# A stacked product for the fifth tile of h, a constant tile for the tiny sum, and a new plan for block 1

## The edit

It has four parts. First, the fifth HN tile takes w_tok2's last 64 token columns, high and low, as one 128-column stationary operand (GpSimd copies the low ones beside the high ones once): four matmuls give high by (high, low) in rows 0 to 63 and low by (high, low) in rows 64 to 127, and VectorE adds x and the two halves in three operations. Before, it was six matmuls, one more that added x, and one copy. Second, the 1e-9 is added from a constant tile. Third, block 1 has a new plan, with the turn of tile 4 a group later. Fourth, `turn_u` comes before `turn` in a group, and PE also waits for the last earlier user of a whole bank from another group of side jobs.

```diff
-    PLAN_1 = {1: "SC.0 SC.1", 6: "PV.0 SC.2", 8: "PV.1 SC.3", 10: "PV.2 SC.4", 14: "PV.3 PV.4",
-              15: "M.0", 16: "M.1", 17: "HN.0 HN.1", 18: "HN.2 HN.3", 19: "HN.4"}
+    PLAN_1 = {1: "SC.0 SC.1", 6: "PV.0 SC.2", 8: "PV.1 SC.3", 10: "SC.4", 11: "PV.2", 14: "PV.3", 15: "PV.4",
+              16: "M.0 M.1", 17: "HN.0 HN.1", 18: "HN.2 HN.3", 19: "HN.4"}
...
-    TURNS_P_1 = {6: 0, 7: 1, 10: 2, 13: 3, 14: 4}
+    TURNS_P_1 = {6: 0, 7: 1, 10: 2, 13: 3, 15: 4}
...
+            pool.wait_ge(wlo, WL_TOK)
+            nc.gpsimd.tensor_copy(t2h[:, :, S:S + REM], t2l[:, :, KS * P:S]).then_inc(t2_stacked, 1)
...
-                nc.vector.tensor_scalar(sums, sums, 1e-9, None, ALU.add).then_inc(sum_eps, 1)
+                nc.vector.tensor_tensor(sums, sums, tiny[0:n, :], ALU.add).then_inc(sum_eps, 1)
...
                 if t == KS:
-                    nc.vector.tensor_copy(u_rem[REM:P, :], bank[REM:P, :]).then_inc(sum_x, 1)
+                    nc.vector.tensor_tensor(rem_spare[REM:P, :], bank[0:REM, :], x_rem[0:REM, :].bitcast(F32),
+                                            ALU.add).then_inc(rem_sum, 1)
+                    nc.vector.tensor_tensor(u_rem[REM:P, :], bank[REM:P, :], x_rem[REM:P, :].bitcast(F32),
+                                            ALU.add).then_inc(sum_x, 1)
+                    dve.wait_ge(rem_sum, b - 1)
+                    dve.wait_ge(sum_x, (b - 1) * NT)
+                    nc.vector.tensor_tensor(u_rem[REM:P, :], u_rem[REM:P, :], rem_spare[REM:P, :], ALU.add).then_inc(u_ready, 1)
...
+                    for part, b, c in turned_at(j, g):
+                        turn_u(part, b, c)
                     turns = (TURNS_0, TURNS_1, TURNS)[min(j, 2)]
                     if j < B - 1 and g in turns and j + turns[g][0] < B:
                         turn(j + turns[g][0], turns[g][1])
-                    for part, b, c in turned_at(j, g):
-                        turn_u(part, b, c)
...
             def token_down_natural(t, bank):
-                ts = slice(t * P, (t + 1) * P) if t < KS else slice(S - P, S)
+                if t == KS:
+
+                    for n, x in enumerate((mh, ml)):
+                        for k_ in range(KT):
+                            last = nc.tensor.matmul(bank, t2h[:, k_, KS * P:S + REM], x[:, k_, :], start=(n + k_ == 0),
+                                                    stop=(n == 1 and k_ == KT - 1))
+                    return last
+                ts = slice(t * P, (t + 1) * P)
...
-                if t == KS:
-                    last = nc.tensor.matmul(bank, stack_r[:, :], x_rem[:, :], start=False, stop=True)
...
             def users_before(job):
...
+                for n in BANKS[job]:
+                    earlier = [other for other in in_bank[n][:in_bank[n].index(job)] if full_no[other] != full_no[job]]
+                    if earlier and earlier[-1] not in found:
+                        found.append(earlier[-1])
```

More of the change, by code:

```diff
@@ L171, in build @@
     in_half = {(n, half): [job for job in SEQ if (n, half) in halves(job)] for n in range(8) for half in "sv"}
+    in_bank = {n: [job for job in SEQ if n in BANKS[job]] for n in range(8)}
     full_no, with_scores, last_values = dict(number), {}, {}
@@ L210, in build @@
         srec, at = place("srec", [P, 2, H], F32, at)
+        tiny, at = place("tiny", [P, H], F32, at)
         bn, at = place("bn", [P, 2 * NT, 6], F32, at)
@@ L233, in build @@
         xh, at = place("xh", [P, KS, C], F32R, at)
+        rem_spare, _ = place("rem_spare", [P, C], F32, at)
         xl, at = place("xl", [P, KS, C], F32R, at)
@@ L244, in build @@
         t1rem_l, at = place("t1rem_l", [P, T1], F32R, at)
-        t2h, at = place("t2h", [P, KT, S], F32R, at)
+        t2h, at = place("t2h", [P, KT, S + REM], F32R, at)
         t2l_raw, _ = place("t2l_raw", [P, KT, S], F32, at)
@@ L358, in build @@
         ident_ready = sem("ident_ready")
+        tiny_ready = sem("tiny_ready")
         ident_r_ready = sem("ident_r_ready")
         whi = sem("whi")
+        t2_stacked = sem("t2_stacked")
         whi_pool = sem("whi_pool")
@@ L376, in build @@
         sum_x = sem("sum_x")
+        rem_sum = sem("rem_sum")
         u_ready = sem("u_ready")
@@ L427, in build @@
         W_FIRST = [(t1h[:, :, :], t1l_raw[:, :, :], t1l[:, :, :]), (t1rem_h[:, :], t1rem_raw[:, :], t1rem_l[:, :]),
-                   (t2h[:, :, :], t2l_raw[:, :, :], t2l[:, :, :])]
+                   (t2h[:, :, 0:S], t2l_raw[:, :, :], t2l[:, :, :])]
         WL_TOK = len(W_FIRST)
@@ L660, in u_out @@
             def u_out(b, t):
+                sp.wait_ge(u_ready, (b - 2) * NT + t + 1)
                 if t < KS:
-                    sp.wait_ge(u_ready, (b - 2) * KS + t + 1)
                     sp.dma_start(u_dram[b, t * P:(t + 1) * P, :], x_nat[:, t, :]).then_inc(u_stored[t], DMA)
                 else:
-                    sp.wait_ge(sum_x, (b - 1) * NT)
                     sp.dma_start(u_dram[b, KS * P:S, :], u_rem[REM:P, :]).then_inc(u_stored[t], DMA)
@@ L1196, in split_x2 @@
                 low(x2l[:, c, cols], x2l_raw[:, c, cols], x2h[:, c, cols]).then_inc(x2_lo, 1)
+            nc.vector.memset(tiny[:, :], 1e-9).then_inc(tiny_ready, 1)
+            dve.wait_ge(tiny_ready, 1)
             for kind, b, t in PRO_DVE:
@@ L1413, in token_down_natural @@
             def token_down_natural(t, bank):
-                ts = slice(t * P, (t + 1) * P) if t < KS else slice(S - P, S)
+                if t == KS:
[5 more added lines that the diff above has]
+                ts = slice(t * P, (t + 1) * P)
                 for k_ in range(KT):
                     for e, (w, x) in enumerate(three(t2h[:, k_, ts], t2l[:, k_, ts], mh[:, k_, :], ml[:, k_, :])):
-                        last = nc.tensor.matmul(bank, w, x, start=(k_ == 0 and e == 0),
-                                                stop=(t < KS and k_ == KT - 1 and e == 2))
-                if t == KS:
-                    last = nc.tensor.matmul(bank, stack_r[:, :], x_rem[:, :], start=False, stop=True)
+                        last = nc.tensor.matmul(bank, w, x, start=(k_ == 0 and e == 0), stop=(k_ == KT - 1 and e == 2))
                 return last
@@ L1482, in side_job @@
                         pe.wait_ge(part_lo, parts["M", b, KT - 1])
+                    if t == KS:
+                        pe.wait_ge(t2_stacked, 1)
                     last = token_down_natural(t, bank)
```

## What the kernel has to compute

```python
# attention in chunks of 64 tokens: q, k, v are (8, 8, 576, 64)
scores = scale * np.matmul(q_c, k_c.transpose(0, 1, 2, 4, 3))
scores = scores - np.max(scores, axis=-1, keepdims=True)
attn = np.exp(scores)
attn = attn / (np.sum(attn, axis=-1, keepdims=True) + 1e-09)
x = np.matmul(attn, v_c)                    # laid out as (8, 576, 512)
# first mixer: tokens (576 -> 256 -> 576), then channels (512 -> 1536 -> 512)
xt = x.transpose(0, 2, 1)
h = np.maximum(xt @ w_tok1, 0.0) @ w_tok2
u = x + h.transpose(0, 2, 1)
h2 = np.maximum(u @ w_ch1, 0.0) @ w_ch2
x = u + h2
# second mixer: w_in (512 -> 1024), layer norm of one half, w_spatial over tokens, gate, w_out
```

## Baseline

| what | before |
|---|---|
| median of 3 runs | 1212.78 us (1212.44 to 1213.66) |
| the profiled execution: its time, its span | 1213.17 us, 1211.4 us |
| PE busy | 1190.9 us, 98% of the span |
| DVE busy | 604.3 us, 50% |
| ACT busy | 316.6 us, 26% |
| POOL busy | 300.2 us, 25% |
| PE in the chain that ended last | 96% |
| granted PE clock | full speed in every slice |

### One profiled run, no edit

How to read it: one execution, slowest core, us unless ns; L and a number is a source line. 1 busy time by engine, 2 the same in 40 slices (tenths; PEclk the granted TensorE clock), 3 DMA queues, 4 the chain that set the end, 5 groups by cost and what they waited for, 6 DMA issues and landing times.

```text
span 1211.4 us, 20301 instructions
## 1 busy us (share of the span) xinstructions
PE 1190.9 (98%) x7898; PEld 1017.2 (84%) x7898; DVE 604.3 (50%) x1272; ACT 316.6 (26%) x615; POOL 300.2 (25%) x415
## 2 busy tenths in 40 slices
PE   6999999999999999999999999999999999999998
PEld 5877877788888888888888888889989988998997
DVE  5364463763754754746643251165634643562552
ACT  5442111121220221221221121134323332442422
POOL 4572143451542441632603051040000000000000
PEclk9999999999999999999999999999999999999999
DMA  9563153563563552643601811211110210201001
GB/s 235 121 127 69 48 118 73 124 146 69 113 138 90 124 119 67 155 98 81 154 11 44 194 38 35 77 37 53 62 44 1 79 70 9 79 36 44 1 10 70
DMA packets 260767, 98.79 MB, mean 82 GB/s; under 512 B 227968, under 2 KB 238208, under 8 KB 260672
## 3 DMA queue, kind: packets, MB, share of 16 engines
q1 hardware_dynamic: 195104, 66.49, 22.4%
q0 software_dynamic: 12192, 24.99, 7.4%
q10 hardware_dynamic: 53376, 6.02, 3.5%
HBM read 64.36 MB, written 33.03 MB: 80 GB/s over the span
## 4 chain that ended last, share of the span: by engine, by line
PE 96%; DVE 1%; ACT 1%; issue 0%; DMA 0%; ACTq 0%; POOL 0%; SPq 0%; DVEq 0%
PE acc L1520 24%; PE hid L1505 24%; PE acc L1368 16%; PE hid L1368 9%; PE side L1368 9%; PE side L1417 3%; PE side L1377 3%; PE side L1469 2%; PE side L1453 1%; PE hid L1377 1%; PE side L1410 1%; PE side L1396 0%; DMA k_pro<-in_k 0%; PE acc L1442 0%; PE side L1382 0%
## 5 line engine op out<-in xcount | busy, mean ns | idle before, releaser
L1122 DVE SCALAR_TENSOR_TENSOR hidl<-hid,hidh 128x512 fp32r<-128x512 f32 x108 | 74.2, 687 | 199.6 <-ACT hidh L899 199.6
L1520 PE MATMUL acc<-hidh,w2h 128*128 128x512 f32 x432 | 170.7, 395 | 0.1
L1520 PE MATMUL acc<-hidh,w2l 128*128 128x512 f32 x432 | 168.3, 390 | 0.0
L1520 PE MATMUL acc<-hidl,w2h 128*128 128x512 f32 x432 | 168.3, 390 | 0.0
L899 ACT ACTIVATE hidh<-hid 128x512 fp32r<-128x512 f32 x108 | 64.6, 598 | 368.2 <-PE hid L1505 365.5
L1505 PE MATMUL hid<-uh_a,w1h 128*128 128x512 f32 x240 | 95.0, 396 | 2.2 <-DVE ul_a L1119 2.2
L1520 PEld LDWEIGHTS acc<-hidh,w2h 128*128 128x128 f32 x432 | 81.1, 188 | 18.1 <-DVE hidl L1122 0.8
L1520 PEld LDWEIGHTS acc<-hidh,w2l 128*128 128x128 f32 x432 | 81.1, 188 | 17.1
L1520 PEld LDWEIGHTS acc<-hidl,w2h 128*128 128x128 f32 x432 | 81.1, 188 | 16.2
L1505 PE MATMUL hid<-uh_a,w1l 128*128 128x512 f32 x240 | 93.6, 390 | 0.0
L1505 PE MATMUL hid<-ul_a,w1h 128*128 128x512 f32 x240 | 93.5, 389 | 0.0
(11 more groups left out here) (317 smaller groups left out, 2687.0 us busy)
## 6 DMA issues: line engine op xcount, KB each, us to landing
x2l_raw<-x_scratch SPq DMA_DIRECT2D x32, 256.0 KB, 4.9
out<-out_tile SPq DMA_DIRECT2D x32, 256.0 KB, 2.0
vn<-in_v POOLq DMA_DIRECT2D x126, 64.0 KB, 2.5
kn<-in_k SPq DMA_DIRECT2D x448, 16.0 KB, 2.1
p_scratch<-prob POOLq DMA_DIRECT2D x24, 256.0 KB, 2.8
prob<-p_scratch POOLq DMA_DIRECT2D x96, 64.0 KB, 2.7
u_scratch<-x_nat SPq DMA_DIRECT2D x24, 256.0 KB, 2.1
qn<-in_q ACTq DMA_DIRECT2D x324, 16.0 KB, 2.2
```

The costliest lines, as they stand in the source:

```text
L1122: return nc.vector.scalar_tensor_tensor(lo, src, 0.0, hi.bitcast(F32), op0=ALU.max, op1=ALU.subtract)
L1520: last = nc.tensor.matmul(acc[:, c, :], w, x, start=(f == 0 and e == 0), stop=(f == KF - 1 and e == len(ops) - 1))
```

## Measured

Run time went down by 0.51%.

| | before | after |
|---|---|---|
| median, 6 runs each | 1213.39 us (1212.44 to 1215.9) | 1206.76 us (1206.46 to 1211.08) |
| ratio | | 0.9949, 95% interval 0.9937 to 0.9962 |
| profiled execution: its time, its span | [given ahead of the prediction] | 1211.08 us, 1209.2 us |
| PE busy | | 1189.3 us |
| DVE busy | | 610.8 us |

The profiled execution of the changed kernel is the slowest of its six; the other five took 1206.46 to 1206.99 us. Where it lost 4 us is told at the end; that lies ahead of all that the change touches on PE, so the two traces are compared from the second PV job of block 1 on.

The account below looks back on a forecast made before the run. PE, busy 98% of the span, was taken to bound the kernel wherever the change acts. Matmuls 4.1 + waits 2.5 + turn order 0.1 - large/small changes 0.3 = 6.4 us less: 1206.4 us, range 1204.8 to 1208.8 us.

Parts of the forecast that it names:

- PE bounds the kernel: Six batches' fifth HN tiles: three of seven matmuls fewer, 0.68 us a tile, shorten the run one for one, 4.1 us.
- The two VectorE operations more per batch: Two more 64-row operations per batch on half-idle VectorE; nothing on PE waits for that sum within the group.
- the two stalls: Block 1: PE's waits before PV.2 (1.26 us) and PV.4 (1.27 us) should vanish with jobs one group later, 2.5 us.
- the price of two more changes between large and small matmuls: Block 1's new plan: two more places where PE changes between large and 64x64 matmuls, allowed 0.3 us.
- The wait for ul_a: Around the start of block 2: PE's 2.2 us wait moves forward and stays, perhaps 0.1 us shorter by turn order.
- The strongest way to the other side: Bank waits, later block 1 jobs and extra VectorE operations cost about 1 us in each of six batches; near 1213 us.
- the bank waits: Added PE waits on jobs a whole group apart should find their semaphore reached, though PV.2 behind SC.4 is tight.
- The constant tile: Adding the 1e-9 from a constant tile changes nothing on PE.

Follow-up runs that it names:

- the stacked product alone: Kernel before with only the fifth HN tile's four matmuls and three VectorE operations in place of seven and one; 1209.62 us, ratio 0.9958.

## Looking back

### Why the prediction was right, and which terms were off

The forecast was 1206.4 us, in 1204.8 to 1208.8 us; the kernel took 1206.76 us, 6.6 us less than the 1213.39 us before. The main cause is TensorE's own queue: 18 matmuls of 512 columns fewer, 4.1 us, on an engine that hardly waits in that part of the run, and two stalls of that engine removed from block 1, 2.1 us net.

**PE bounds the kernel, so a matmul less is 0.227 us less.** Right, and it is the larger part. Seven matmuls per fifth tile took 1.58 us and four take 0.91 us; of the three that are gone, two went because high and low columns share a matmul, and one because VectorE now adds x. With the stacked product alone, the run from the second PV job of block 1 to the last matmul got 4.35 us shorter against the 4.1 us that 18 x 0.227 gives, and with three matmuls per tile put back into the changed kernel it got 3.76 us longer, 4.1 us without a 0.3 us wait that only the changed kernel's trace has. The spacing, not a matmul's own 0.39 us in the trace, is the price: 18 x 0.39 would have been 7.0 us. The Trainium skill, in "TensorE: Matmul & The Clock Gate", section "Back-to-back issue gap", gives about 216 ns between isolated matmuls of 512 columns and about 131 ns sustained with weight loads. This trace, a weight load with every matmul and float32r operands, shows 227 ns at the full granted clock, near the first and not the second.

**The two VectorE operations more per batch cost nothing.** Right. VectorE's busy time rose from 604.3 to 610.8 us, and with the stacked product alone PE's wait for the u tile at the start of block 2 stayed 1.62 us.

**The new plan of block 1 takes away the two stalls, less the price of changing between large and small matmuls.** Right in sum, with both terms too small. The waits were put at 2.5 us and the price of two more changes between large and small matmuls at 0.3 us, 2.2 us together; with the plan alone the run from the second PV job of block 1 to the last matmul got 2.20 us shorter, 2.13 us of it in block 1. By the distance between starts the stalls were 1.33 us (PV.2) and 1.45 us (PV.4: 1.96 us behind PV.3 where 0.51 us is usual), 2.8 us together; the profile's idle time, 1.26 and 1.27 us, starts from a modelled end of the matmul before. The 0.3 us stood on no row: a pair of small jobs costs 1.29 us between large matmuls and the two apart 1.64 us, so two pairs taken apart cost 0.7 us. That leaves 2.1 us. That the errors of the two terms nearly cancel is luck. What PE stood for was VectorE's turn of the tile's probabilities: PV.2 and PV.4 started 0.11 and 0.09 us after it ended, and in the changed kernel it ends 2.5 and 1.7 us ahead of them.

**The wait for ul_a moves forward with PE and stays.** Right. ul_a is the low part of u that block 2 reads; the longest wait for it read 1.62 us before, 1.62 us with the plan alone and 1.62 us with the stacked product alone. The order of the turns took 0.29 us from it, where 0.1 us was forecast: with that order and the constant tile alone it read 1.33 us. In the kernel before, VectorE turned kn and qn, then u, then waited 0.17 us for ScalarE's high part; now it turns u first, and the turns of kn and qn fill that time.

**The strongest way to the other side, about 1 us of new waits in each batch, did not come.** The changed kernel's trace has one new wait, 0.32 us before a PV job of batch 7, which the trace with three matmuls put back does not have; with the bank waits and the plan alone the run from the start of block 2 to the last matmul was 969.63 us against 969.70 us, so the bank waits are met before PE comes to them.

The whole, from the second PV job of block 1 on: 4.1 for the matmuls, 2.1 for the plan, 0.3 for the order, less 0.3 for the one new wait, is 6.2 us; the traces show 6.18 us. The forecast was 6.4 us, taken from 1212.78 us, the median of the first three runs; the medians of six runs differ by 6.6 us. So the 0.4 us between the forecast and the measured time lies within the scatter of the runs, and that it is so small is in part luck: the order gave 0.2 us more than forecast, the plan 0.1 us less, and the new wait took 0.3 us that the forecast did not have.

**The constant tile.** The runs show nothing on PE that is owed to it, as forecast, though it was tried only together with the order of the turns. The addition on 128x8 elements took 0.17 us in nearly all its forty calls in either form, and once, in block 0, 2.3 us. The kernel before (duration in ns, shortest, median, longest), then the changed one with GpSimd beside it:

```profile
L1104 DVE TENSOR_SCALAR ssum<-ssum x40: 163/172/2322, 16.3 to 606.1; 128x8 f32<-128x8 f32 x32, 64x8 f32<-64x8 f32 x8
```

```profile
L1112 DVE TENSOR_TENSOR ssum<-ssum,tiny x40: 157/167/2301, 15.7 to 604.6; 128x8 f32<-128x8 f32 x32, 64x8 f32<-64x8 f32 x8
...
78.53 2.35 POOL L799 TENSOR_TENSOR w2l<-w2l_raw,w2h 128x1024 fp32r<-128x1024 f32 x1
78.60 2.30 DVE L1112 TENSOR_TENSOR ssum<-ssum,tiny 128x8 f32<-128x8 f32 x1
```

The slow one starts 0.07 us after a GpSimd subtraction of 2.35 us and ends with it. The Trainium skill, in "SBUF — State Buffer", section "SBUF: two separate sides", says that VectorE and GpSimd hold one pair of ports by an exclusive lock, and that VectorE asks for it with a two-port mode or with two inputs from SBUF against a GpSimd operation that reads SBUF. The trace agrees for the second form, which has two inputs from SBUF: it was held 2.30 us. The first form, with one input, was held 2.32 us; by that rule it would need the two-port mode, which no view here shows.

### What to carry to other kernels

Where TensorE's queue has no gaps, price a change by the distance between starts of like matmuls, and count matmuls: two products that share the moving operand and use half the columns of the array each can go side by side as one. Move a small job one group later when the trace shows the engine standing before it, but charge each pair taken apart 0.35 us. Where the profile puts a wait down to "issue", look at what ended just before the wait did on the other engines: here it was VectorE's turn, 0.1 us earlier each time. When gains are near 0.2%, compare distances between the same two starts in two traces, since whole runs scattered by more than that: the 32 executions of the kernel before spread over 0.6%.

### What the runs showed of the hardware

One execution of the changed kernel took 4 us longer than the other five, and its trace shows two places. Windows of its trace (stretch, busy us of PE, PEld, DVE, ACT, POOL, then the granted clock, DMA share and GB/s):

```profile
17.50:20.00 2.50, 1.83 (x39) 1.30 (x36) 2.34 (x5) 1.46 (x3) 0.00 (x0) 0.56 1.09 285
20.00:22.50 2.50, 2.50 (x30) 2.17 (x34) 2.09 (x5) 1.89 (x5) 0.00 (x0) 0.50 1.17 267
...
80.00:82.50 2.50, 0.00 (x0) 0.00 (x0) 2.43 (x5) 0.86 (x2) 0.88 (x1) 1.00 0.29 42
82.50:85.00 2.50, 2.43 (x8) 2.17 (x9) 1.76 (x3) 2.10 (x3) 1.75 (x1) 0.53 0.14 20
```

From 80.0 to 82.5 us PE had no work at all, waiting for xl (the low part of x), and the granted clock behind it fell to 0.53, the 1.2 GHz level, for about 3.4 us. With the stacked product alone the same came in block 0: a wait of 2.65 us for xl, clock 0.50 behind it. In the four other traces that wait was 1.40 to 1.45 us and the clock stayed at 1.00. Around 20 us the clock of this execution was at 0.50 too, for some 10 us, behind short waits of the prologue. Why is open: in the trace with three matmuls put back PE was busy 3.84 of the 7.5 us from 12.5 to 20.0 us, no more than the 4.12 us here, and its clock stayed at 1.00.

In both traces with the longer wait in block 0, ScalarE's issue of six loads of q ahead of it took longer (4.18 and 4.00 us) than in the four others (2.73 to 2.78 us). The kernel before, then the changed one:

```profile
69.15 2.78 ACTq L945 DMA_DIRECT2D qn<-in_q  x6
```

```profile
70.26 4.18 ACTq L953 DMA_DIRECT2D qn<-in_q  x6
```

ScalarE's next hidden tile started 0.1 us after the last of these issues in both, at 72.03 and 74.54 us. That is 2.51 us later in the changed kernel's trace, 1.11 us of it already there when the issues began and 1.40 us from the issues; PE's wait for xl ended 2.49 us later (82.57 for 80.08), 8 us behind the issues. So 1.4 us more in the DMA issues of ScalarE was followed by a wait of PE twice as long and then by the lower clock. This is read from the order and the distances of the rows; no run changed the issues. Why they took longer is open. The trace with three matmuls put back, which has all of the change, shows none of it. A mean granted clock of 0.992 to 0.994 over the run, as in this execution, is also found in three of the 32 executions of the kernel before (1216.38 to 1219.56 us). So it is not put down to the change.
